# Linear attention, top-1 experts and a gated MLP in one program on one core: the attention step, its routing and three seams between stages are put in another order

## What was changed

- **The PE step.** `turn(i + 1)` is put ahead of the state's product. The product (now L1160) is cut into two halves of 64 tokens, so that it takes 16 matmuls with 64 columns of weights instead of 8 with 128. PE waits for the step's mask ahead of the state's part (and of `ranks`) and no more right before the last product.
- **The DVE step.** One mask instruction over both banks in the place of two; `r_out(i + 1)` right behind it, into one of two buffers of `rT`; `ruk_sum` moves from bank 2 to bank 1. `attention_rows(i)` comes before any routing. The routing is cut in four pieces, `search`, `choose`, `place`, `give_shares`, on four steps in a row (table `ROUTE_AT`; the last two groups of it have fewer). The small operands `best`, `chosen` (a second copy) and `seen` of these pieces lie in PSUM too. The set-up comes behind `attention_rows(0)`.
- **The splitting of the first weights** (`HI_AT`, `LO_AT`) comes at other steps; the factors of the fifth group are made at step 22 instead of 23, so that ACT has two scalings of it left for the tail instead of four.
- **First window.** Its rows are loaded in two halves, from SP and from ACT, as soon as all stores have landed; the tables aren't waited for.
- **Into the MLP.** `bT` of the first block is made in the last window; a one-column Silu in the last window makes ACT load its table there.
- **In the MLP.** Gate and val use banks 0 and 1 for even f, 6 and 7 for odd f; `to_out` runs two f behind (three buffers of `act_hi` and `act_lo`), and the last two blocks f of the last m are done tile by tile.

The diff, cut to its core:

```diff
@@ -344,18 +350,26 @@
...
+        def load_first_rows(eng, half):
+
+            at = slice(half * WT // 2, (half + 1) * WT // 2)
+            eng.dma_start(xg[0:WP, at, :], x_sorted[half * W // 2:(half + 1) * W // 2, :].rearrange("(t p) n -> p t n", p=WP)
+                          ).then_inc(xg_in, 16)
...
+        rank_p, keep_p, chosen_p = of_bank5(320, E), of_bank5(328, E * B), of_bank5(360, E * B)
+        seen_p, best_p, soft_sum_p = of_bank5(392, E), of_bank5(400, B), of_bank5(404, B)
...
@@ -363,21 +377,28 @@
...
+        def gates(f):
+
+            return (bank[0], bank[1]) if f % 2 == 0 else (bank[6], bank[7])
...
-        HI_AT = (2, 3, 4, 5, 8, 9, 10, 11)
-        LO_AT = (5, 6, 7, 8, 11, 12, 13, 14)
-
-        CHOOSE_AFTER, RANK_AFTER, SHARE_AFTER = 2, 3, 4
+        HI_AT = (2, 3, 4, 5, 7, 8, 9, 10)
+        LO_AT = (3, 4, 5, 6, 8, 9, 10, 11)
+
+
+        ROUTE_AT = ((5, 6, 7, 8), (9, 10, 11, 12), (13, 14, 15, 16), (17, 18, 19, 19), (21, 21, 22, 22))
+        EXPS_AT = [search + 1 for search, _, _, _ in ROUTE_AT]
+        RANKS_AT = [slots for _, _, slots, _ in ROUTE_AT]
...
-        for first, n in GROUPS[:CH - 1]:
-            for i in range(first, first + n):
-                step = i + n + SHARE_AFTER
-                SCALE_IN.setdefault(min(step, STEPS), []).append(i)
-                STORE_AFTER.setdefault(min(step + 1, STEPS - 1), []).append(i)
+        for (first, n), (_, _, _, shares) in zip(GROUPS, ROUTE_AT):
+            for b in range(n):
+                step = shares + 1 + (b if shares + n < STEPS else b // 2)
+                SCALE_IN.setdefault(step, []).append(first + b)
...
@@ -443,6 +464,8 @@
...
+            sp.wait_ge(x_stored, 16 * STEPS)
+            load_first_rows(sp, 0)
...
@@ -474,8 +498,6 @@
...
-            sp.wait_ge(x_stored, 16 * STEPS)
-            load_rows(0)
...
@@ -641,27 +663,26 @@
...
-                for half in range(2):
-                    dve.wait_ge(scored, 2 * i + half + 1)
-                    dve.copy_predicated(attn[:, half, :, :], causal[:].unsqueeze(1).to_broadcast([P, PAIRS, P]),
-                                        bank[2 + half][:].rearrange("p (q t) -> p q t", q=PAIRS)).then_inc(masked, 1)
+                dve.wait_ge(scored, i + 1)
+                dve.copy_predicated(attn[:].rearrange("p e q t -> p (e q) t"), causal[:].unsqueeze(1).to_broadcast([P, H, P]),
+                                    s_banks[:].rearrange("p e (q t) -> p (e q) t", q=PAIRS)).then_inc(masked, 1)
+                if i < STEPS - 1:
+                    r_out(i + 1)
...
-                if i < STEPS - 1:
-                    r_out(i + 1)
...
@@ -706,17 +727,20 @@
...
-            def choose(g, rank, keep):
...
+            def search(g):
...
+                top, rank = (best_p, rank_p) if n == B else (best[:], rank_w[:])
...
-                done(dve.tensor_reduce(best[:, 0:n], gate_l, AX.X, ALU.max))
+                done(dve.tensor_reduce(top[:, 0:n], gate_l, AX.X, ALU.max))
...
+
+            def choose(g):
...
+                if n == B:
+                    done(dve.tensor_tensor(chosen_p.rearrange("p (e b) -> p e b", e=E), found, rank, ALU.is_equal))
...
@@ -734,23 +765,30 @@
...
+                before_it = seen_p if n == B else seen[:]
...
-                dve.tensor_tensor(seen[:], seen[:], run_by[n][:, :, n - 1], ALU.add).then_inc(ranks_read, 1)
+                dve.tensor_tensor(seen[:], before_it, run_by[n][:, :, n - 1], ALU.add).then_inc(ranks_read, 1)
...
+                chosen = chosen_p.rearrange("p (e b) -> p e b", e=E) if n == B else chosen_by[n][:]
...
-                                              chosen_by[n][:].rearrange("p e b -> p b e"), ALU.add, ALU.mult))
+                                              chosen.rearrange("p e b -> p b e"), ALU.add, ALU.mult))
...
@@ -761,24 +799,26 @@
             r_out(0)
             for i in range(STEPS):
                 attention_step(i)
+                attention_rows(i)
                 if i == 0:
                     set_routing_up()
-                for g, (first, n) in enumerate(GROUPS[:CH - 1]):
-                    if i == first + n - 1 + CHOOSE_AFTER:
-                        choose(g, rank_p, keep_p)
-                    if i == first + n - 1 + RANK_AFTER:
+                for g, (search_at, choose_at, place_at, shares_at) in enumerate(ROUTE_AT):
+                    if i == search_at:
+                        search(g)
+                    if i == choose_at:
+                        choose(g)
+                    if i == place_at:
                         place(g)
-                    if i == first + n - 1 + SHARE_AFTER:
-                        give_shares(g, soft_sum_p)
-                attention_rows(i)
+                    if i == shares_at:
+                        give_shares(g)
...
@@ -842,6 +882,11 @@
...
-                    if not last:
-                        if f in COPY_AT:
+                    if f in COPY_AT:
+                        if last:
+                            pair_lo(0, COPY_AT.index(f))
+                        else:
                             x_lo(j + 1, COPY_AT.index(f))
...
@@ -926,9 +965,8 @@
...
-                for g, (first, n) in enumerate(GROUPS):
-                    if i == first + n - 1 + RANK_AFTER:
-                        exps(g)
+                if i in EXPS_AT:
+                    exps(EXPS_AT.index(i))
...
@@ -942,18 +980,18 @@
...
+            act_e.wait_ge(x_stored, 16 * STEPS)
+            load_first_rows(act_e, 1)
...
@@ -973,6 +1011,17 @@
...
+
+            def pair_hi(m, c):
+                if at_end(m, 0):
+
+                    act_e.wait_ge(y_copied_act, (KC - 1) * end)
+                    act_e.wait_ge(y_copied_dve, end)
+                if at_end(m, 1):
+                    act_e.wait_ge(y_copied_act, (KC - 1) * (end + 1))
+                    act_e.wait_ge(y_copied_dve, end + 1)
+                    act_e.wait_ge(f_split, FC2)
+                act_e.copy(block_of(m, 0, c), y_all[:, c, bass.ds(m * BN, BN)]).then_inc(b_hi, 1)
...
@@ -987,25 +1036,24 @@
...
-                    if f in COPY_AT and not last:
-                        x_hi(j + 1, COPY_AT.index(f))
+                    if f in COPY_AT:
+                        if last:
+                            pair_hi(0, COPY_AT.index(f))
+                        else:
+                            x_hi(j + 1, COPY_AT.index(f))
                     if last and SPLIT_LAG <= f < SPLIT_LAG + EARLY:
                         hi_slice(f - SPLIT_LAG)
+            act_e.activation(silu_first[:], ident[:, 0:1], ACT.Silu)
...
@@ -1049,6 +1094,7 @@
...
+                wait(pe, bonus_done, i - 1)
...
@@ -1094,32 +1140,33 @@
...
-                wait(pe, masked, 2 * i)
...
-                            mm.then_inc(scored, 1)
+                        mm = pe.matmul(s_banks[:, half, q * P:(q + 1) * P], head_rows(kT, half, q),
+                                       head_rows(rT[:, i % 2, :], half, q), start=True, stop=True)
+                mm.then_inc(scored, 1)
                 if i >= 2:
                     logits_mm(i - 2)
+                if i < STEPS - 1:
+                    turn(i + 1)
                 wait(pe, x_made, i)
                 if c:
                     wait(pe, state_done, PAIRS * (i - B + 1))
                     for q in range(PAIRS):
-                        for half in range(2):
-                            pe.matmul(y_banks[:, half, q * D:(q + 1) * D], head_rows(rT, half, q), state[rows_of(half), b, q, :],
-                                      start=(q == 0), stop=False, skip_group_check=True)
-                if i < STEPS - 1:
-                    turn(i + 1)
+                        for t in range(2):
+                            for half in range(2):
+                                at = slice(q * P + t * HALF, q * P + (t + 1) * HALF)
+                                pe.matmul(y_banks[rows_of(t), half, q * D:(q + 1) * D], rT[rows_of(half), i % 2, at],
+                                          state[rows_of(half), b, q, :], start=(q == 0), stop=False, skip_group_check=True)
                 wait(pe, state_added, min(i, STATES))
-                for g, (first, n) in enumerate(GROUPS):
-                    if i == first + n - 1 + RANK_AFTER:
-                        ranks(g)
+
+                pe.wait_ge(masked, i + 1)
+                if i in RANKS_AT:
+                    ranks(RANKS_AT.index(i))
                 pe.wait_ge(loaded[b], 48 * c + 48)
                 if c < CH - 1:
-                    wait(pe, ranks_read, sum(first + n - 1 + RANK_AFTER < i for first, n in GROUPS))
+                    wait(pe, ranks_read, sum(at < i for at in RANKS_AT))
                     for h in range(H):
                         at = h % 2 * HALF
...
@@ -1128,7 +1175,6 @@
...
-                pe.wait_ge(masked, 2 * i + 2)
...
@@ -1215,27 +1261,28 @@
...
                 hi, lo = f_slice(f_hi_early, f_hi_late, f), f_slice(f_lo_early, f_lo_late, f)
...
```

(18 more changed lines are left out.)

107 lines of the change are left out of this document (53 added, 54 removed).

## The computation

```python
# 1: linear attention with a decayed state; B=4, H=8, S=768, D=48
for t in range(S):
    kt, vt, rt = (k[:, :, t], v[:, :, t], r[:, :, t])
    cur = np.einsum('bhd,bhe->bhde', u[None] * kt, vt)
    y[:, :, t] = np.einsum('bhd,bhde->bhe', rt, state + cur)
    state = w[None, :, :, None] * state + np.einsum('bhd,bhe->bhde', kt, vt)
# 2: top-1 of 8 experts; 3072 rows of 384, hidden 1024
logits = x @ w_gate
e_idx = np.argmax(logits, axis=1)
...
eom = 1.0 / (1.0 + np.exp(-(x @ w_output_gate)))
for e in range(E):
    mask = e_idx == e
    ...
    h = np.maximum(x[mask] @ w1[e], 0.0)
    ye = h @ w2[e]
    out[mask] = gate_w[mask, None] * eom[mask, e, None] * ye
# 3: gated MLP, hidden 1536
g = x @ w_gate
silu = g * (1.0 / (1.0 + np.exp(-g)))
val = x @ w_val
return (silu * val @ w_out).astype(np.float32)
```

## Baseline

| | |
|---|---|
| time, median of 3 runs | 875.17 us (871.74 to 879.63) |
| time of the profiled execution | 873.29 us |
| its span in the profile | 871.1 us |
| PE busy | 841.4 us (97%), 6208 matmuls |
| DVE, ACT, POOL busy | 299.1, 281.2, 270.8 us |
| granted TensorE clock, mean | 0.976 of full |
| attention, first scores to last output product | 12.1 to 156.4 us |
| tail of the routing and first rows | to 176.4 us |
| experts | to 406.7 us |
| gated MLP and output | to 871.1 us |

### Its profile

How to read it: one execution, slowest core, us unless ns; L and a number is a source line. 1 busy time by engine, 2 the same in 40 slices (tenths; PEclk the granted TensorE clock), 3 DMA queues, 4 the chain that set the end, 5 groups by cost and what they waited for, 6 DMA issues and landing times.

```text
span 871.1 us, 16337 instructions
## 1 busy us (share of the span) xinstructions
PE 841.4 (97%) x6208; PEld 764.3 (88%) x6208; DVE 299.1 (34%) x582; ACT 281.2 (32%) x559; POOL 270.8 (31%) x209
## 2 busy tenths in 40 slices
PE   7998999889999999998999999999999999999995
PEld 6887888789999999998888888888888888888885
DVE  7787787522222222222213222322222222232221
ACT  1544343324444444443433212221221222122212
POOL 5777665415555545553341100010010001001001
PEclk9998898899999999999999999999999999999999
DMA  9985563365566556543210100000000000001000
GB/s 180 194 178 112 111 140 74 105 187 127 139 180 174 140 140 175 138 145 108 82 29 1 38 1 0 1 36 0 0 36 0 0 6 30 0 0 37 1 1 36
DMA packets 138889, 67.06 MB, mean 77 GB/s; under 512 B 86232, under 2 KB 136536, under 8 KB 138840
## 3 DMA queue, kind: packets, MB, share of 16 engines
q1 hardware_dynamic: 135768, 56.91, 27.2%
q0 software_dynamic: 3072, 9.45, 2.9%
HBM read 51.76 MB, written 14.59 MB: 76 GB/s over the span
## 4 chain that ended last, share of the span: by engine, by line
PE 90%; DVE 5%; DMA 2%; issue 1%; SPq 1%; ACT 0%; POOL 0%; POOLq 0%; DVEq 0%
PE bank L1159 25%; PE bank L1161 25%; PE bank L1160 25%; PE bank L1101 3%; PE y_banks L1135 3%; PE y_banks L1112 2%; DMA xg<-x_sorted 1%; PE bank L1048 1%; PE bank L1068 1%; PE bank L1053 1%; PE bank L1126 1%; DVE shifted L719 1%; PE y_banks L1168 1%; PE bank L1076 1%; DVE attn L652 0%
## 5 line engine op out<-in xcount | busy, mean ns | idle before, releaser
L537 POOL TENSOR_TENSOR w_lo<-raw,w_hi 128x768 fp32r<-128x768 f32 x64 | 118.0, 1843 | 116.3 <-ACT w_hi L901 116.3
L869 DVE TENSOR_TENSOR act<-silu,bank 128x512 f32<-128x512 f32 x72 | 49.5, 688 | 289.0 <-PE bank L1161 278.3
L590 POOL DMA_INDIRECT out_dram<-o_out,sorted_token x24 | 23.5, 980 | 380.1 <-ACT o_out L1014 374.6
L1160 PE MATMUL bank<-bT,f_hi_late 128*128 (+1 forms) x288 | 112.8, 392 | 0.0
L1161 PE MATMUL bank<-bT,f_lo_late 128*128 (+1 forms) x288 | 112.8, 392 | 0.0
L1159 PE MATMUL bank<-bT,f_hi_late 128*128 (+1 forms) x288 | 112.1, 389 | 0.0
L1006 ACT ACTIVATE silu<-bank 128x512 f32<-128x512 f32 x72 | 43.1, 598 | 175.6 <-PE bank L1161 175.6
L1008 ACT CAST act_hi<-act 128x512 fp32r<-128x512 f32 x72 | 44.7, 621 | 157.4 <-DVE act L869 157.4
L834 DVE SCALAR_TENSOR_TENSOR h_lo<-bank,h_hi 128x416 fp32r<-128x416 f32 x64 | 37.9, 592 | 150.3 <-ACT h_hi L965 150.3
L965 ACT ACTIVATE h_hi<-bank 128x416 fp32r<-128x416 f32 x64 | 33.2, 518 | 129.0 <-PE bank L1161 129.0
L1159 PE MATMUL bank<-h_hi,w_hi 128*128 128x416 f32 x192 | 69.2, 361 | 0.0
(11 more groups left out here) (178 smaller groups left out, 1618.7 us busy)
## 6 DMA issues: line engine op xcount, KB each, us to landing
raw<-in_moe_w_dram SPq DMA_DIRECT2D x128, 192.0 KB, 3.0
x_sorted<-zeros SPq DMA_DIRECT2D x8, 625.6 KB
xg<-x_sorted SPq DMA_DIRECT2D x8, 625.6 KB
k_in<-in_k_dram SPq DMA_DIRECT2D x24, 192.0 KB, 3.0
r_in<-in_r_dram SPq DMA_DIRECT2D x24, 192.0 KB, 3.8
v_in<-in_v_dram SPq DMA_DIRECT2D x24, 192.0 KB, 4.2
raw<-in_moe_w_gate_dram SPq DMA_DIRECT2D x12, 192.0 KB, 2.6
raw<-in_moe_w_val_dram SPq DMA_DIRECT2D x12, 192.0 KB, 2.8
```

The source lines that it names most:

```text
L537: pool.tensor_tensor(w_lo[:, f, :], raw[:, f % RAW, 0:WC], w_hi[:, f, :].bitcast(F32), ALU.subtract).then_inc(w_split, 1)
L869: dve.tensor_tensor(act[:, par, :], silu[:, par, :], bank[1][:], ALU.mult).then_inc(act_made, 1)
L1160: pe.matmul(ps, a_hi, b_lo_, start=False, stop=False)
```

## Measured

New time over old: 0.9713, so faster.

The changed kernel takes 849.47 us (median of four runs, 847.18 to 851.79), the one before 873.45 us on the same chip: the ratio is 0.9713, with a 95% interval of [0.9655, 0.9771]. Its profiled execution took 848.9 us with a span of 847.1 us, 24.0 less than the span before. In attention the lines have moved: scores L1146, state's product L1160, state part L1173, transposes L1114, output product L1181; the turns are L1093 and L1099, the mask L673, the rows L698.

The account below looks back on a forecast made before the run. PE bounds the kernel, busy nearly throughout, with 14.2 us lost in attention. Gains 10.6 + 2.9 - 1.0 + 5.0 + 2.1 = 19.6 from 873.29 give 853.7; with most of 1.9 for the median, 855, range 847 to 865.

Parts of the forecast that it names:

- plain steps of 5.49: Attention, sign of being right: scores 5.49 us apart in nearly all steps, as before the change.
- a last store 8.4 behind: Tail, sign of being right: the last store begins about 8.4 us behind the last output product.
- the cut product: State's product in attention: 32 records at 33 ns, 1.06 us, so no change; bounds 0.5 and 4.1 us.
- the tail: Attention's end to first window's rows: last store 2.5 us sooner, load 0.4 sooner, halves worth nothing; together 2.9 us.
- the rival that gave 845: State's product in attention at 0.5 us a step, giving 845 us; chance 8%.
- the four-step routing: DVE in attention: routing hides under PE's step, its mask ready before PE asks, so all 14.2 us lost go.
- the 14.2 us: Attention's 22 steps before the change: time lost against PE's pitches, 132.46 us taken where 118.3 was counted.
- The set-up: Step 0 of attention: set-up and a mask now stand before PE goes on, costing 1.0 us.
- The windows' start: First window: a longer idle of some 1.6 us may bring the low clock; -1.0 us, between 0 and -3.
- Into the MLP: MLP's start: gap 2.33 us, slow matmuls behind it 1.55 and the wait for act 1.1 go; together 5.0.
- The end: Last m of the MLP: one more to_out behind the last gate products, last act 2.1 us earlier; gain 2.1.
- The lateness in attention (863): Rival in attention: POOL's or DVE's step longer than counted, low clock following, 5 to 10 us come back; 17%.

Follow-up runs that it names:

- the wait for the routing: Changed kernel, but PE's state part waits for the step's routing operations and the mask's wait is at the output product again: 847.46 us, ratio 0.9666.
- rows behind: Changed kernel with attention_rows(i) moved back behind the routing's pieces, operands still in PSUM: 850.38 us, ratio 0.9724.
- later fill: Changed kernel with PE's state part waiting for the routing, plus fill(0) four steps later and the ranks' mask made in step 3: 846.90 us, ratio 0.9656.
- one load: Changed kernel with the first window's rows in one load from SP, none from ACT: 853.1 us, ratio 0.9738.
- half the columns: Changed kernel with the state's product over 24 of each head's 48 columns, the other half left out: 854.93 us, one run.
- turns behind: Changed kernel with turn(i + 1) moved back behind the state's product, r's second buffer kept: 851.75 us, ratio 0.9695.

## Afterwards

### Why the prediction was right, and where its sizes were off

The forecast was 855, range 847 to 865; the median is 849.5. The sign held, and so did the mechanisms at the routing and at the seams. That the number came so near is in part luck, since errors stand against each other: the cut product gave 8.4 us where nothing was forecast, the rest of attention gave 7.9 where 11.6 was, and the tail 0.6 where 2.9 was. The kernel that the forecast described, with the product at its old price, takes 858.4. Of what was to show it, plain steps of 5.49 and a last store 8.4 behind did not come, and PE waited for k in a plain step (0.22 at 67.66), which it had named as a sign of being wrong.

- **The cut product.** This is the term that was mis-sized. "The nearest row is L1135" gave 33 ns a record and no change; it takes 19 ns. L1135 has 128 rows, so two of its records fill the array and not four; that this makes the difference is argued, and it can't be the whole of it, since two records of L1112 fill the array as well and cost 64 ns each. Twenty products at 0.61 for 1.03 are 8.4 us. The bound from below, 0.5 us a step, was nearly it, and the rival that gave 845 for it had 8%. Undone, it costs 7.0 in attention. The Trainium skill's page "TensorEngine Tiling (Array Packing)", section "Restrictions", by which column tiling turns off fast weight load, named no loss that shows here: the cut records are the cheapest of all. Whether the old form had that mode is not shown.
- **What attention loses.** The forecast had 2.6 us lost over the 22 steps. By pitches of the changed kernel (two steps of 4.46, sixteen of 5.08, three of 5.09 - 0.50 = 4.59, a last one of 3.6, ranks 3.0) they would take 110.6. They take 116.15, so 5.6 are lost. Steps 2 and 3 lose 0.4 each at the mask, which I counted at 0.1: the wait stands ahead of the state part now. The two steps in which PE waits for k lose 1.2 (0.5 counted). The last step loses 1.3 at the mask, as counted. Each set of ranks adds 0.78 and not 0.6, together 0.9. The step from 120.44 loses 0.5, of it some 0.3 at the mask, and the one from 125.55 another 0.5, not at the mask but in the break beside two stores; no term of mine had that. With the product uncut it is 123.11 against 118.3, 4.8 lost, 0.9 of it in the scores at half speed. A small slip is mine too: 0.65 + 1.55 + 1.4 makes 3.6 for the mask's end behind two pieces, not 3.75.
- **What hides the routing.** I gave the gain to the four-step routing as a whole. The runs divide it in part: with all six operands in SBUF attention takes 9.8 us more, though three of them were in PSUM before the change, and the two changes of order, rows and turns, carry nothing that can be measured by themselves. Whether they would with SBUF operands was not tried. And the 14.2 us were not the routing's alone to give: the cut by itself, with the old routing, took 12.2 off attention, 3.8 more than its products, and the clock there rose from 0.92 to 0.97. Why the half speed was shorter in that run is not shown.
- **The set-up**, +1.0: met by the table's +1.0, but half of it is the first scores, 0.5 later. Between the first scores and step 2 there are 10.8 to 12.3 us in runs that differ in nothing up to there, so this row can't test 1.0. PE's wait of 2.6 in it is real, and 1.1 of it went with the wait for the routing.
- **The tail**, 2.9: 0.6 came. "The last begins some 8.4 behind" was 153.02 - 141.13 = 11.9. Of the 3.5 missing, 2.3 are the late start of the last rows, though holding the stores back removed that start and won nothing; the ranks at half speed (granted clock 0.73 in the stretch) may be part of the rest. The halves of the load, taken for nothing by row and by rule, gave 1.0: the traces disagree there with the Trainium skill, page "DMA: Bandwidth & Descriptors", section "Issuing engines are not separate DMA queues", by which only the time of issuing is saved (SP's takes 0.34 us here).
- **The windows' start**, -1.0: it came out at +0.7. The first window ran at the full clock (1.00 from 160 to 170, where it was 0.83 from 176 to 186), and that outweighs the wait of 1.7 for the second window's rows, where 0.5 stood before. The risk was real: in five of the variants (rows behind, later fill, one load, half the columns, turns behind) the granted clock fell to between 0.72 and 0.89 in a stretch of 10 us at this wait, which is part of what their times differ by.
- **Into the MLP**, 5.0: 5.6 with 2.33 for the gap; undone, 4.9. **The end**, 2.1: 1.9.
- **Rivals.** The lateness in attention (863) was half right in its place, the mask and k: attention lost 3.0 us more than counted, less than half of it there, and without low clock.

### What to carry to other kernels

Where contraction and stationary columns are both at most 64, four quarter products in turn cost 19 ns a record here, if neighbours in the stream go to different quarters and banks; the nearest row, at 33 ns, was no price for them, and one edit to the kernel before would have measured it. The operands of small operations on DVE beside a busy POOL belong in PSUM before any reordering is tried; here that was worth more than both orders. A cheaper step on the bound engine makes every wait inside it arrive earlier, so the slack of the other engines has to be counted again with the new step.

### What was not expected of the hardware

- Two halves of a load, issued by SP and ACT, took 4.68 us (4.4 to 5.1 over all runs that have them), one load from SP 5.70, 5.69 and 5.76.
- Waits of 1.3 to 4.9 us called "remote", while stores from POOL follow each other at 1.28: in the profiles of the changed kernel and of all twelve others, at DVE, ACT or both, in most with breaks of 0.4 to 0.5 in PE's product. They came with the kernel before too, once its product was cut. The profile of the kernel before itself has eight such stores in a row and none of these waits. Holding the stores moved them; what makes them stays open.
